# Attention: the locality bits of a pair of heads by four fp32 matmuls of its raw rows, in two column halves of the array

### What is the reference?

```python
q_bits = (np.einsum('bhsd,dk->bhsk', q, proj) > 0).astype(np.int64)
k_bits = (np.einsum('bhsd,dk->bhsk', k, proj) > 0).astype(np.int64)
powers = 2 ** np.arange(n_bits)
q_bucket = np.sum(q_bits * powers, axis=-1)
k_bucket = np.sum(k_bits * powers, axis=-1)
mask = q_bucket[:, :, :, None] == k_bucket[:, :, None, :]
scores = scale * np.matmul(q, k.transpose(0, 1, 3, 2))
scores = np.where(mask, scores, -1000000000.0)
...
return np.matmul(attn, v)
```

### What does the change do?

The bits of a pair are made from its raw fp32 rows, both heads stacked in 128 partitions (`q_pair`, `k_pair`), which are loaded for this by DMA; the fp32r parts and the stacked copies of low parts (`t_q`, `t_k`) no longer enter them, and the parts of the projection and the operations that made them go. Both sides of a pair are one item: for each half of the positions one matmul of the keys into array columns 0 to 63 and one of the queries into columns 64 to 127, both with the same weights. They stand in step 7, between the values and the turn. VectorE compares the queries before its move of step 7 and the keys after it, and only the second comparison frees the item. At the start the first pair is loaded as 64-row halves into `q_pair` and `k_pair`; ScalarE makes six copies of 64 rows, GpSimd four operations, VectorE three low parts, and the bits are two items of two fp32 matmuls each.

```diff
+    q_pair = nc.alloc_sbuf_tensor_at("q_pair", [P, S], F32, offset=shared.w_lo_at)
+    k_pair = nc.alloc_sbuf_tensor_at("k_pair", [P, S], F32, offset=shared.w_lo_at + 4 * S)
...
+    def bits_item(pair):
+        return 4 + 13 * (pair - 1) + 8 if pair else 1
...
# sync
+        def load_pair(pair, signals):
+            for rows, raw, sems in ((q_pair, q_t, signals[0:2]), (k_pair, k_t, signals[2:4])):
+                for j in range(2):
+                    sp.dma_start(rows[D * j:D * j + D, :], raw[2 * pair + j, 0:D, :]).then_inc(sems[j], 16)
+        load_pair(0, first_loaded)
...
-            sp.dma_start(as_f32(t_q[half, h // 2 % 2, :]), as_f32(q_st[0:D, h % 4, :]))\
-              .then_inc(t_q_copied[h // 2 % 2], 16)
...
-            sp.dma_start(as_f32(t_k[half, :]), as_f32(k_mask[0:D, h % 4, :])).then_inc(t_k_copied, 16)
...
+                if h // 2 + 1 < PAIRS:
+                    load_pair(h // 2 + 1, [q_pair_loaded] * 2 + [k_pair_loaded] * 2)
...
# gpsimd, start
+            round_high(pool, q_mask[0:D, j, :], q_pair[half, :], one[half, :]).then_inc(first_copies, 1)
...
+        round_high(pool, k_hi[D:P, 0, :], k_pair[0:D, :], one[0:D, :]).then_inc(first_copies, 1)
...
+        pool.tensor_tensor(k_mask[0:D, 1, :], k_pair[D:P, :], as_f32(k_hi[D:P, 1, :]), ALU.subtract)\
+            .then_inc(first_copies, 1)
...
# tensor
-        def bits(pair, side):
+        def bits(pair, item, sides):
             if item >= 2:
                 pe.wait_ge(items_used, item - 1)
             for c in range(2):
                 cols = slice(c * HS, (c + 1) * HS)
...
-                for i, (w, x) in enumerate(parts):
-                    last = pe.matmul(score_ps[item % 2][:, c, 0:HS], w, x, start=(i == 0),
-                                     stop=(i == len(parts) - 1))
+                for rows, raw in sides:
+                    last = pe.matmul(score_ps[item % 2][rows, c, 0:HS], proj_pair[:, :], raw[:, cols], start=True, stop=True)
             last.then_inc(items_ready, 1)
+        def pair_bits(pair):
+            pe.wait_ge(q_pair_loaded, 32 * pair)
+            pe.wait_ge(k_pair_loaded, 32 * pair)
+            bits(pair, bits_item(pair), ((slice(0, D), k_pair), (slice(D, P), q_pair)))
...
                 values(w - 1, i // 2)
+            if s == 7 and pair + 1 < PAIRS:
+                pair_bits(pair + 1)
             turn(n)
...
-            if s == 7 and pair + 1 < PAIRS:
-                bits(pair + 1, 0)
-            if s == 8 and pair + 1 < PAIRS:
-                bits(pair + 1, 1)
...
# vector, step
+            if s == 7 and pair + 1 < PAIRS:
+                query_bits(pair + 1)
             move_right(n)
             if w >= 1 and i == 0:
                 invert(w - 1)
             if s == 7 and pair + 1 < PAIRS:
-                query_bits(pair + 1)
-            if s == 8 and pair + 1 < PAIRS:
                 key_bits(pair + 1)
...
# vector, start
+        dve.wait_ge(first_highs, 1)
+        dve.tensor_tensor(q_st[D:P, 0, :], q_pair[0:D, :], as_f32(q_st[0:D, 0, :]), ALU.subtract).then_inc(first_lows, 1)
+        dve.wait_ge(first_highs, 2)
+        dve.tensor_tensor(q_st[D:P, 1, :], q_pair[D:P, :], as_f32(q_st[D:P, 1, :]), ALU.subtract).then_inc(first_lows, 1)
+        dve.wait_ge(consts_loaded, 16)
         query_bits(0)
+        dve.wait_ge(first_highs, 4)
+        dve.tensor_tensor(k_mask[0:D, 0, :], k_pair[0:D, :], as_f32(k_hi[0:D, 0, :]), ALU.subtract).then_inc(first_lows, 1)
+        dve.wait_ge(key_consts_loaded, 16)
         key_bits(0)
...
# scalar, start
+        for dst, src, loaded in ((q_st[top, 0, :], q_pair[top, :], 0), (q_st[low, 1, :], q_pair[low, :], 1),
+                                 (q_st[top, 1, :], q_pair[low, :], 1), (k_hi[top, 0, :], k_pair[top, :], 2),
+                                 (k_hi[low, 1, :], k_pair[low, :], 3), (k_hi[top, 1, :], k_pair[low, :], 3)):
+            act.wait_ge(first_loaded[loaded], 16)
+            act.activation(dst, src, ACT.Copy).then_inc(first_highs, 1)
```

More of the change, by code:

```diff
@@ L92, in attention @@
     q_bits = sb("q_bits", [P, S], BF16)
-    p_raw = sb("p_raw", [P, 2, P])
-    pq_hi = sb("pq_hi", [P, 2, P], F32R)
-    pk_st = sb("pk_st", [P, 2, P], F32R)
+    proj_pair = sb("proj_pair", [P, D])
+    key_consts = sb("key_consts", [P, 6])
+    g_rest = sb("g_rest", [P, 10 * D])
     assert nc.sbuf_base - shared.prob_at >= 32 * NC
@@ L100, in attention @@
     v_sb = sb("v_sb", [P, 4, QT, D])
-    pq_lo = sb("pq_lo", [P, 2, P], F32R)
-    pk_top = sb("pk_top", [P, 2, P], F32R)
     eps_col = sb("eps_col", [P, 1])
@@ L117, in attention @@
     first_loaded = [sem(f"first_loaded{i}") for i in range(4)]
-    proj_ready = sem("proj_ready")
-    proj_highs = sem("proj_highs")
-    cleared = sem("cleared")
+    ident_ready = sem("ident_ready")
+    proj_loaded = sem("proj_loaded")
+    key_consts_loaded = sem("key_consts_loaded")
+    q_pair_loaded = sem("q_pair_loaded")
+    k_pair_loaded = sem("k_pair_loaded")
     eps_set = sem("eps_set")
@@ L125, in attention @@
     first_lows = sem("first_lows")
+    first_copies = sem("first_copies")
+    q_compared = sem("q_compared")
     items_ready = sem("items_ready")
@@ L129, in attention @@
     k_masked = sem("k_masked")
-    t_q_copied = [sem("t_q_copied0"), sem("t_q_copied1")]
-    t_k_copied = sem("t_k_copied")
-    both_made = sem("both_made")
     k_copied = sem("k_copied")
@@ L159, in score_item, with parts @@
         pair, s = divmod(n - 2, PS)
-        return 4 + 14 * pair + s + ((s > 7) + (s > 8) if pair + 1 < PAIRS else 0)
-    def bits_item(pair, side):
-        return side if pair == 0 else 4 + 14 * (pair - 1) + (8, 10)[side]
+        return 4 + 13 * pair + s + (s > 7 if pair + 1 < PAIRS else 0)
+    def bits_item(pair):
+        return 4 + 13 * (pair - 1) + 8 if pair else 1
+    def parts(h, n):
+        return 4 * (h - 2) + n
     def pair_scored(pair):
@@ L176, in load_v @@
               .then_inc(v_loaded[(h // 2) % 2], 16)
[L179 to L187, removed]
+        def load_pair(pair, signals):
[3 more added lines that the diff above has]
+        load_pair(0, first_loaded)
+        load_qk(2, [heads_loaded[0]] * 2)
         load_qk(3, [heads_loaded[1]] * 2)
@@ L190, in sync @@
             load_v(h)
+        sp.wait_ge(first_copies, 4)
+        sp.wait_ge(first_highs, 6)
+        sp.wait_ge(first_lows, 3)
+        sp.wait_ge(items_ready, bits_item(0) + 1)
+        load_pair(1, [q_pair_loaded] * 2 + [k_pair_loaded] * 2)
         for h in range(2, BH):
-            sp.wait_ge(head_parts, 4 * h + 1)
+            sp.wait_ge(head_parts, parts(h, 1))
             sp.dma_start(as_f32(q_mask[0:D, h % 4, :]), as_f32(q_st[0:D, h % 4, :])).then_inc(q_copied[h % 4], 16)
-            half = slice(h % 2 * D, h % 2 * D + D)
-            sp.dma_start(as_f32(t_q[half, h // 2 % 2, :]), as_f32(q_st[0:D, h % 4, :]))\
-              .then_inc(t_q_copied[h // 2 % 2], 16)
-            sp.wait_ge(head_parts, 4 * h + 4)
-            if h >= 4 and h % 2 == 0:
-                sp.wait_ge(items_ready, bits_item(h // 2 - 1, 1) + 1)
-            sp.dma_start(as_f32(t_k[half, :]), as_f32(k_mask[0:D, h % 4, :])).then_inc(t_k_copied, 16)
+            sp.wait_ge(head_parts, parts(h, 4))
             if h + 2 < BH:
@@ L211, in sync @@
             if h % 2 == 1:
-                sp.wait_ge(items_used, bits_item(h // 2, 1) + 1)
+                sp.wait_ge(items_used, bits_item(h // 2) + 1)
                 sp.dma_start(as_f32(k_mask[D:P, h % 4, :]), as_f32(k_mask[D:P, h % 4 - 1, :])).then_inc(k_copied, 16)
-        sp.wait_ge(head_parts, 4 * BH)
-        sp.wait_ge(items_ready, bits_item(PAIRS - 1, 1) + 1)
+                if h // 2 + 1 < PAIRS:
+                    load_pair(h // 2 + 1, [q_pair_loaded] * 2 + [k_pair_loaded] * 2)
+        sp.wait_ge(items_ready, bits_item(PAIRS - 1) + 1)
         for u in range(4):
@@ L224, in gpsimd @@
     def gpsimd(pool):
-        pool.memset(one[:, :], 1.0).then_inc(proj_ready, 1)
-        pool.memset(ident[:, :], 0.0).then_inc(proj_ready, 1)
-        pool.wait_ge(proj_ready, 2)
+        pool.memset(one[:, :], 1.0).then_inc(ident_ready, 1)
+        pool.memset(ident[:, :], 0.0).then_inc(ident_ready, 1)
+        pool.wait_ge(ident_ready, 2)
         pool.affine_select(out=ident[:, :], in_=ident[:, :], compare_op=ALU.not_equal, fill=1.0,
[L229 to L236, removed]
+                           base=0, pattern=[[-1, P]], channel_multiplier=1).then_inc(ident_ready, 1)
+        for j in range(2):
+            pool.wait_ge(first_loaded[j], 16)
+            if j:
+                pool.wait_ge(first_copies, 1)
+            else:
+                pool.wait_ge(ident_ready, 3)
+            half = slice(D * j, D * j + D)
+            round_high(pool, q_mask[0:D, j, :], q_pair[half, :], one[half, :]).then_inc(first_copies, 1)
+        pool.wait_ge(first_loaded[2], 16)
+        pool.wait_ge(first_copies, 2)
+        round_high(pool, k_hi[D:P, 0, :], k_pair[0:D, :], one[0:D, :]).then_inc(first_copies, 1)
```

(103 more changed lines are left out.)

### What does the profiler show before the change?

The page is one execution under the profiler, slowest core; times in us unless marked ns, Lnnn a source line. Parts: engine busy times, 40 slices in busy tenths (PEclk is TensorE's granted clock), DMA queues, the critical chain, the costliest instruction groups (busy, mean ns, idle before and its releaser), DMA issues.

```text
span 1506.1 us, 19807 instructions
## 1 busy us (share of the span) xinstructions
PE 1498.1 (99%) x7721; PEld 1295.2 (86%) x7721; DVE 705.0 (47%) x1248; ACT 557.4 (37%) x1034; POOL 562.0 (37%) x420
## 2 busy tenths in 40 slices
PE   8999999999999999999999999999999999999999
PEld 7777777888888888999889988999889998899888
DVE  7767763111122466654444544444444444444444
ACT  7777776444453522234123232231222312223221
POOL 5644654444443533315133152331522415324040
PEclk9999999999999999999999999999999999999999
DMA  5443323333221201011010110110101101011011
GB/s 177 128 136 94 108 88 126 99 98 96 94 93 40 73 1 57 7 50 56 1 56 14 43 57 0 57 31 26 56 1 56 43 14 57 1 57 52 5 39 60
DMA packets 38173, 88.32 MB, mean 59 GB/s; under 512 B 4736, under 2 KB 6912, under 8 KB 38080
## 3 DMA queue, kind: packets, MB, share of 16 engines
q1 hardware_dynamic: 37792, 86.92, 18.5%
q10 hardware_dynamic: 288, 0.13, 0.0%
HBM read 74.26 MB, written 3.15 MB: 51 GB/s over the span
## 4 chain that ended last, share of the span: by engine, by line
PE 99%; DVE 1%; DMA 0%; ACT 0%; issue 0%; SPq 0%; ACTq 0%
PE ps L1069 12%; PE ps L1070 12%; PE ps L1068 12%; PE wide_ps L1000 10%; PE wide_ps L1002 10%; PE wide_ps L1001 10%; PE ps L354 5%; PE ps L369 5%; PE wide_ps L654 3%; PE ps L707 3%; PE wide_ps L655 3%; PE ps L708 3%; PE wide_ps L656 3%; PE ps L709 3%; PE wide_ps L310 2%; PE wide_ps L311 2%
## 5 line engine op out<-in xcount | busy, mean ns | idle before, releaser
L1070 PE MATMUL ps<-w_lo,ge_hi 128*128 128x512 f32 x768 | 300.2, 391 | 0.0
L1069 PE MATMUL ps<-w_hi,ge_lo 128*128 128x512 f32 x768 | 299.9, 391 | 0.0
L1068 PE MATMUL ps<-w_hi,ge_hi 128*128 128x512 f32 x768 | 299.4, 390 | 0.0
L947 POOL TENSOR_TENSOR w_lo<-stage_a,w_hi 128x512 fp32r<-128x512 f32 x64 | 63.7, 1016 | 513.6 <-ACT w_hi L1163 513.6
L1343 DVE SCALAR_TENSOR_TENSOR out_sb<-ps,route,out_sb 128x512 f32<-128x512 f32 x168 | 126.1, 751 | 228.4 <-PE ps L1070 228.4
L1199 ACT ACTIVATE ge_hi<-c 128x384 fp32r<-128x384 f32 x192 | 96.9, 525 | 296.3 <-DVE c L1305 167.2
L1070 PEld LDWEIGHTS ps<-w_lo,ge_hi 128*128 128x128 f32 x768 | 144.1, 188 | 30.3
L1069 PEld LDWEIGHTS ps<-w_hi,ge_lo 128*128 128x128 f32 x768 | 144.2, 188 | 28.6
L1068 PEld LDWEIGHTS ps<-w_hi,ge_hi 128*128 128x128 f32 x768 | 144.3, 188 | 28.4
L1000 PE MATMUL wide_ps<-xa_hi,w_hi 128*128 128x384 f32 x448 | 150.5, 336 | 0.1
L1002 PE MATMUL wide_ps<-xa_hi,w_lo 128*128 128x384 f32 x448 | 150.1, 335 | 0.0
(11 more groups left out here) (176 smaller groups left out, 2967.2 us busy)
## 6 DMA issues: line engine op xcount, KB each, us to landing
staged<-slices SPq DMA_DIRECT2D x44, 512.0 KB, 3.6
stage_a<-slices SPq DMA_DIRECT2D x32, 512.0 KB, 5.1
stage_b<-slices SPq DMA_DIRECT2D x64, 256.0 KB, 2.8
k_raw<-k_t SPq DMA_DIRECT2D x15, 384.0 KB, 4.2
q_raw<-q_t SPq DMA_DIRECT2D x13, 384.0 KB, 3.4
v_sb<-v_p SPq DMA_DIRECT2D x16, 192.0 KB, 2.5
out<-out_sb SPq DMA_DIRECT2D x12, 256.0 KB, 2.0
q_mask<-q_st SPq DMA_DIRECT2D x14, 192.0 KB, 4.3
```

The costliest lines, as they stand in the source:

```text
L1068: pe.matmul(bank, ge_hi[:, f, rows], w2_hi[:, f, :], start=(f == 0), stop=False)
L1069: pe.matmul(bank, ge_lo[:, f, rows], w2_hi[:, f, :], start=False, stop=False)
L1070: last = pe.matmul(bank, ge_hi[:, f, rows], w2_lo[:, f, :], start=False, stop=(f == 3))
```

### What were the times without the change?

| | |
|---|---|
| time, median of 3 | 1507.06 us (1507.05 to 1507.48) |
| the profiled execution's own time | 1507.94 us |
| its span | 1506.1 us |
| PE busy | 1498.1 us (99%) |
| PE weight loads busy | 1295.2 us (86%) |
| DVE (VectorE) busy | 705.0 us (47%) |
| ACT (ScalarE) busy | 557.4 us (37%) |
| POOL (GpSimd) busy | 562.0 us (37%) |
| chain that ended last | PE 99%, DVE 1% |

### What did the forecast say?

The prediction took TensorE as the limit where the change acts; net 0.45 us over seven pairs, 3.2 us, plus 3.0 us at the start made 6.2 us saved, giving 1501.0 us, range 1497.8 to 1504.3.

### Faster or slower?

Change in run time: +0.45%.

The kernel became about half a per cent slower: 1514.08 us (1513.51 to 1516.78) against 1507.81 us before on the same chip, ratio 1.0045, 95% interval 1.0034 to 1.0056. The forecast was 1501.0 us. The profiled execution took 1513.62 us.

The account below looks back on a forecast made before the run.

Parts of the forecast that it names:

- The experts stage: Last of the two feed-forward stages, its code unchanged; the forecast's sum has no term for it.
- TensorE's own saving per pair: Attention, each pair from the second on: 2.26 us of matmuls removed, 1.3 us added, 0.95 us saved on TensorE.
- The strongest way to a slower kernel: Attention: column halves sharing weights do not overlap, a pair costs 2.9 us, kernel near 1512 us; chance of slower 0.03.
- The wait given back per pair: Attention: TensorE waits 0.5 us for the buffer that both VectorE comparisons must free, leaving net 0.45 us saved per pair.
- The start: Before the first scores: they come near 10.6 instead of 13.93 us; counted as 3.0 us saved.

### Why was the prediction wrong?

The changed kernel took 1514.08 us instead of the 1507.81 before, and the forecast was faster, 1501.0. The main cause of the slowdown lies outside the part that was changed: new tiles shifted the addresses of the operands of a later stage, which costs about 4.0 of the 5.5 us by which the profiled execution's span grew. The other 1.5 us are attention: 1.0 gained at the start, 2.6 lost in seven pairs. Two steps of the forecast failed in kind: the later stages stood in the sum at nothing, and what a pair saves was to be reduced by one wait alone.

- **The experts stage (put at nothing in the sum): +4.0 us, the largest miss.** The forecast took for granted that a stage with unchanged code keeps its time; the experts stage is the last of the two feed-forward stages. Its tiles lie where a tile of attention began, and that place moved by 224 bytes, to 32 past a multiple of 64. The 384-column matmuls that read `xa` then start 176 ns apart instead of 173, and the stage falls back by 0.27 us every 62 us. Thirty-two bytes of padding in the changed kernel took it from 1514.08 to 1510.71 us and brought the stretch from the first to the last of this stage's 168 additions to the output from 850.4 to 845.9 us; 32 bytes in the kernel before, with nothing else, took that one from 1507.78 to 1510.99 us and the stretch from 846.8 to 850.4; 64 bytes there made no such loss (1506.02 us). So the address does it, in both kernels.
- **TensorE's own saving per pair: right.** It was to be 0.95 us: 2.26 us of matmuls gone, 1.3 us of new ones. The new ones measured 1.29 to 1.31 us, and with the comparisons and the mask both cut to a third a pair took 27.83 us instead of the 28.72 before, so 0.89 us came through. The strongest way to a slower kernel, halves that do not overlap, did not happen.
- **The wait given back per pair: the failed step in attention.** It was put at 0.5 us, for VectorE's two comparisons of the bits before TensorE can use their score buffer again. TensorE did stand idle there for 0.49 us, but a pair took 29.09 us where it took 27.83 without what held it up, 1.26 us less. The forecast's path ended with the buffer. On VectorE the clamp of the next scores stands behind the comparisons; on ScalarE their exponential stands behind the clamp, and behind that 1.76 us of mask rows and the move of a turned tile, before TensorE can turn the tile after it. And ScalarE's own list of that stretch was already about as long as TensorE's work, which the change shortened: with the comparisons alone cut to a third, ScalarE still held a pair to 28.60 us, against 28.72 before the change. Two limits lie side by side: cutting the comparisons alone gave 0.49 us, the mask alone 0.41, both 1.26. Instead of 0.45 us saved, a pair lost 0.37, which over seven pairs is 2.6 us lost in place of 3.2 gained.
- **The start: mis-sized, 1.0 us in place of 3.0.** The forecast had VectorE's subtraction of a low part at 1.15 us, the last one of the queries done at 7.18 us as in the kernel before, and the first scores after the first key comparison. ScalarE's first copy began at 4.69 us, not at 3.96 as before, behind four transfers to issue and its table load; the last of the queries' low parts took 2.11 us beside GpSimd's new operations and ended at 8.66 us, not 7.18; and the first scores waited for the second key comparison, since only that one counts the query's buffer as free. They came at 12.91 us, not 10.6. It also varies: in the changed kernel with 32 bytes of padding the first low part took 2.23 us in place of 0.95, and the first scores came at 14.54 us.

The terms nearly close: against the forecast the start lost 2.0 us, the pairs 5.8 and the experts 4.0, together 11.8 of the 13.1 us between 1501.0 and 1514.08. Of the rest, 0.75 us is the kernel before, which ran at 1507.81 instead of 1507.06, and 0.46 the profiled execution, which lies that much under its median.

Not settled: what about 32 past a multiple of 64 slows the matmuls. `tb_lo`, which moved by the same bytes, hardly lost (334 to 336 ns), where `xa_hi` and `ta_lo` went from 335 and 334 to 339. The starts in the traces say a little more. Before the change, a product of six matmuls takes 1040 ns from its start to that of the next. Where all that a product streams moved (`xa_hi` with `ta_lo` or `xa_lo`), it takes 1060 ns in the changed kernel, and 1040 again in the kernel before with its tiles moved by 64 bytes. The products of `xb_hi`, which stream moved and unmoved tiles, take 1039 to 1058 ns in the first of these kernels and 1035 to 1057 in the second, and one of them that streams no moved tile stands there at 1048 and 1057. So the cost is not a fixed price of each moved tile; by what rule it comes is open.

### What carries over to other kernels?

Where a change takes or frees memory ahead of tiles that a later stage reads, keep those tiles' addresses at the multiple of 64 bytes that they had and compare the later stage's time by itself: here 3 ns in a matmul, in a stage nobody touched, cost 4.0 us, more than the 1.5 that the change lost in attention. When work is taken off the engine that bounds a loop, add up the other engines' lists between the same two hand-overs, not only the wait for the buffer in question; two lists that end almost together each hide the other: cutting one gave 0.4 to 0.5 us here, cutting both 1.26. Moving operations to an idle engine at the start is not free if that engine works beside one whose operations it lengthens.

### What did the runs show of the hardware?

- Operands of 384-column fp32r matmuls that begin 32 bytes past a multiple of 64 start 176 ns apart in place of 173 where both alternating operands lie so (`xa_hi` with `ta_lo`); the stage as a whole lost 4.0 us. The values product of attention reads the moved turned probabilities too and kept its 1.44 us.
- Tiles at 64 past a multiple of 128 made that stage's stretch 845.9 us against 846.8 at a multiple of 128.
- A VectorE subtraction of two SBUF operands, 64x768, took 0.95 us in one execution and 2.23 us in another, of the same program but for 32 bytes of padding, both beside a GpSimd operation. In the first it began at 5.57 us, 0.02 before GpSimd's, which took 2.26 us; in the second GpSimd's began first, at 5.52 us, and took 1.46, and the subtraction ended 0.81 us behind it. Which of the two it is moves the start by over a microsecond. The Trainium skill, page "SBUF — State Buffer", section "SBUF: two separate sides", says that VectorE operations with two SBUF inputs and GpSimd operations that read SBUF take one port pair in turn, whichever starts first for its whole instruction; these durations agree with it.
- Four fp32 matmuls of 64 columns by 384, two in each half of the array with the same weights, took 1.29 to 1.31 us in the chain behind a values group; that group, four matmuls with different weights, takes 1.44 us there. By their own records the four took 1.46 us, and two in one half alone 1.50 at the start.
